# Block 1's expert weights in a place of their own, early gathers for the last stage, and w_out scaled on ScalarE

## The edit

Block 1's weights go to `w1_next`, at the place that `win_sb` takes afterwards, and are copied right after block 0's rows. For this the first blocks stand ahead of the loops of VectorE and TensorE. `yab` and `x2` move to places that hold no experts' weights, GpSimd waits for the stored blocks instead of the last block's first layer, and the load of `win_sb` waits for block 1's first layer. ScalarE scales `wout_sb` in eight instructions, GpSimd no longer does.

```diff
@@ -108,14 +108,15 @@
         cursor[0] = routing_at + 3 * F * 4 - 1024
         assert cursor[0] <= 229344, cursor[0]
 
-        yab = at("yab", [P, 2, 2, DM], F32, w1_at + 10240)
+        yab = at("yab", [P, 2, 2, DM], F32, w1_at + 81920)
         e_sb = at("e_sb", [P, F], F32, w1_at + 16384)
         u_sb = at("u_sb", [P, F], F32, w1_at + 20480)
-        x2 = at("x2", [P, DG], F32, w1_at + 24576)
-        win_sb = at("win_sb", [P, W1_TILE, HALF], F32, w1_at + 98304 - 12288)
+        x2 = at("x2", [P, DG], F32, xg_at + DG * 4)
+        win_sb = at("win_sb", [P, W1_TILE, HALF], F32, w1_at + 98304 - 10240)
         wout_sb = at("wout_sb", [P, FT, DM], F32, w1_at + 32768)
 
         w1_now = at("w1_now", [P, W1_TILE, HALF], F32, routing_at)
+        w1_next = at("w1_next", [P, W1_TILE, HALF], F32, w1_at + 98304 - 10240)
         features = at("features", [P, 2, FT, P], F32, hidden_at)
 
         keep = cursor[0]
@@ -397,7 +398,7 @@
                 sp.wait_ge(w2_in[e], 16)
                 sp.sem_inc(expert_ready, 1)
 
-            sp.wait_ge(y_zeroed, 16 * UNREAD)
+            sp.wait_ge(b_hidden, 4 + R)
             for k in range(KF):
                 sp.dma_start(win_sb[:, 2 * k:2 * k + 2],
                              w_in[k * P:(k + 1) * P].rearrange("p (a n) -> p a n", a=2)).then_inc(win_in, 16)
@@ -504,8 +505,11 @@
                 ).then_inc(gathered[b % 2], 16)
 
 
-            pool.wait_ge(b_hidden, 2 * NBLK + R)
             pool.wait_ge(table_ready, 3)
+
+
+            for u in range(2):
+                pool.wait_ge(y_out[u], 16 * ((NBLK - UNREAD + 1 - u) // 2) + 16)
 
             def blocks_of(t):
 
@@ -538,10 +542,6 @@
             pool.sem_inc(s_rs, R)
             for t in range(LEAD):
                 gather_y(t)
-            pool.wait_ge(wout_in, 16)
-            pool.wait_ge(small_in, 32)
-            pool.tensor_tensor(wout_sb[:], wout_sb[:], g_sb[:].unsqueeze(2).broadcast_to([P, FT, DM]),
-                               ALU.mult).then_inc(wout_scaled, 1)
             for t in range(NT):
                 if t + LEAD < NT:
                     gather_y(t + LEAD)
@@ -658,6 +658,11 @@
                                ).then_inc(s_osb, 1)
 
 
+            act.wait_ge(wout_in, 16)
+            act.wait_ge(small_in, 32)
+            for k in range(FT):
+                last = act.activation(wout_sb[:, k], wout_sb[:, k], ACT.Copy, scale=g_sb[:, k:k + 1])
+            last.then_inc(wout_scaled, 1)
             softmax(0, 0)
             square(0)
             with act.Fori(0, NT // 2 - 2) as i:
@@ -888,19 +893,20 @@
             def copy_block(b, u):
                 copy_xT(b, u, b_turned, b_xT)
 
-            def admit(b):
+            def admit(b, place):
 
                 e = dve.value_load(block_expert[0:1, ds(b, 1)], min_val=0, max_val=E - 1)
                 dve.wait_ge(expert_ready, e + 1)
-                dve.wait_ge(b_hidden, 2 * b + R)
+                if place is w1_now:
+                    dve.wait_ge(b_hidden, 2 * b + R)
                 for n in range(2):
                     tiles = slice(0, 2 * KF) if n else slice(2 * KF, W1_TILE)
                     w = w1_sb[:, ds(e, 1), tiles]
-                    last = dve.tensor_copy(w1_now[:, tiles], w.rearrange("p o a n -> p (o a) n"))
+                    last = dve.tensor_copy(place[:, tiles], w.rearrange("p o a n -> p (o a) n"))
                 last.then_inc(expert_here, 1)
 
             dve.wait_ge(y_zeroed, 16 * UNREAD)
-            admit(0)
+            admit(0, w1_now)
 
 
 
@@ -916,11 +922,18 @@
                               ).then_inc(table_ready, 1)
 
             copy_block(0, 0)
-            with dve.Fori(0, (NBLK - 1) // 2) as i:
+
+            dve.wait_ge(table_ready, 3)
+            admit(1, w1_next)
+            copy_block(1, 1)
+            admit(2, w1_now)
+
+            dve.wait_ge(b_hidden, 2 + R)
+            copy_block(2, 0)
+            with dve.Fori(0, (NBLK - 3) // 2) as i:
                 for u in range(2):
-                    b = i * 2 + 1 + u
-                    admit(b)
-
+                    b = i * 2 + 3 + u
+                    admit(b, w1_now)
                     copy_block(b, 1 - u)
 
 
@@ -928,6 +941,7 @@
 
                 dve.wait_ge(s_part, done(t))
                 dve.wait_ge(s_turned, done(t - 1))
+                dve.wait_ge(b_turned, done(NBLK - 2))
                 dve.scalar_tensor_tensor(out=x2[:, 0:DM], in0=yab[:, u, 1], scalar=top_w[:, 1, ds(t, 1)],
                                          in1=yab[:, u, 0], op0=ALU.mult, op1=ALU.add)
                 dve.scalar_tensor_tensor(out=x2[:, DM:DG], in0=yab[:, u, 1, TAIL:DM],
@@ -1164,7 +1178,7 @@
                                          weights[rows, q * QUART:(q + 1) * QUART], start=(q == 0), stop=False)
                 return last
 
-            def first_layer(b, u):
+            def first_layer(b, u, place=w1_now):
 
                 pe.wait_ge(expert_here, done(b))
                 pe.wait_ge(b_xT, done(b))
@@ -1172,12 +1186,12 @@
                 for j in range(4):
                     for n in range(2):
                         rows = slice(ODD_TAIL * n, ODD_TAIL * (n + 1))
-                        pe.matmul(hidden[n][:, j], w1_now[rows, 2 * KF, j * P:(j + 1) * P], xT[rows, u, KF],
+                        pe.matmul(hidden[n][:, j], place[rows, 2 * KF, j * P:(j + 1) * P], xT[rows, u, KF],
                                   start=(j == 0), stop=False)
                 for n in range(2):
                     for j in range(4):
                         for k in range(KF):
-                            last = pe.matmul(hidden[n][:, j], w1_now[:, 2 * k + n, j * P:(j + 1) * P],
+                            last = pe.matmul(hidden[n][:, j], place[:, 2 * k + n, j * P:(j + 1) * P],
                                              xT[:, u, k], start=False, stop=(j == 3 and k == KF - 1))
                     last.then_inc(b_hidden, 1)
 
@@ -1195,14 +1209,20 @@
             turn_block(0, 0, 0)
             first_layer(0, 0)
             turn_block(1, 1, 0)
-            with pe.Fori(0, (NBLK - 3) // 2) as i:
+            first_layer(1, 1, w1_next)
+            turn_block(2, 0, 1)
+            second_layer(0, 0)
+            with pe.Fori(0, (NBLK - 5) // 2) as i:
                 b = i * 2
-                first_layer(b + 1, 1)
-                turn_block(b + 2, 0, i + 1)
-                second_layer(b, 0)
                 first_layer(b + 2, 0)
                 turn_block(b + 3, 1, i + 1)
                 second_layer(b + 1, 1)
+                first_layer(b + 3, 1)
+                turn_block(b + 4, 0, i + 2)
+                second_layer(b + 2, 0)
+            first_layer(NBLK - 3, 0)
+            turn_block(NBLK - 2, 1, (NBLK - 3) // 2)
+            second_layer(NBLK - 4, 1)
             first_layer(NBLK - 2, 1)
             turn_block(NBLK - 1, 0, (NBLK - 1) // 2)
             second_layer(NBLK - 3, 0)
```

## What the kernel has to compute

```python
logits = x @ w_gate
noisy_logits = logits + np.log1p(np.exp(x @ w_noise)) * noise
top2 = np.argpartition(-noisy_logits, 2, axis=1)[:, :2]      # 2 of 8 experts per token
...                                                         # top2_w: softmax of the two
for e in range(E):
    for k in range(2):
        mask = top2[:, k] == e
        h = np.maximum(x[mask] @ w1[e], 0.0)                # 320 -> 1024
        out[mask] += top2_w[mask, k, None] * (h @ w2[e])    # 1024 -> 320
...
h = x @ w_in                                                # 320 -> 1024
e = np.exp(h - np.max(h, axis=-1, keepdims=True))
solu = h * (e / (np.sum(e, axis=-1, keepdims=True) + 1e-09))
mu = np.mean(solu, axis=-1, keepdims=True)
var = np.mean((solu - mu) ** 2, axis=-1, keepdims=True)
return ((solu - mu) / np.sqrt(var + 1e-06) * g_ln) @ w_out  # 1024 -> 320
```

## Where the time went without the edit

| what | value |
|---|---|
| time, median of 3 runs | 547.23 us (545.9 to 548.59) |
| the profiled execution, its own time | 545.34 us |
| its span | 543.6 us |
| TensorE busy (PE) | 503.4 us (93%) |
| VectorE (DVE), ScalarE (ACT), GpSimd (POOL) busy | 229.8, 133.6, 131.3 us |
| PE busy, 125 to 405 us (blocks) | 280.00 of 280.00 us |
| PE busy, 405 to 445 us (the change to the last stage) | 36.09 of 40.00 us |
| ScalarE, 128x320 activation from SBUF to SBUF (L638), mean | 549 ns |
| ScalarE, copy of the last block's result (L621) | 0.42 us from 411.53 us |
| ScalarE, first softmax (L645) | from 423.16 us |

### One profiled run, no edit

The page is one execution under the profiler, slowest core; times in us unless marked ns, Lnnn a source line. Parts: engine busy times, 40 slices in busy tenths (PEclk is TensorE's granted clock), DMA queues, the critical chain, the costliest instruction groups (busy, mean ns, idle before and its releaser), DMA issues.

```text
span 543.6 us, 9910 instructions
## 1 busy us (share of the span) xinstructions
PE 503.4 (93%) x3479; PEld 396.1 (73%) x3480; DVE 229.8 (42%) x470; ACT 133.6 (25%) x281; POOL 131.3 (24%) x126
## 2 busy tenths in 40 slices
PE   2999994279999999999999999999997999999997
PEld 1899994268788887878888787888874566666665
DVE  6398886841212122121212212121207657657663
ACT  3455643001111121111112111111210223323341
POOL 2455440231212112121212212121027213213100
PEclk9999998599999999999999999999998999999999
DMA  6867753666777771111010111101033111211101
GB/s 210 282 203 253 251 163 119 219 194 221 247 236 249 231 249 55 39 41 39 27 53 27 41 39 41 39 27 53 12 122 96 38 36 48 60 36 48 37 13 37
DMA packets 33221, 60.19 MB, mean 111 GB/s; under 512 B 5600, under 2 KB 22336, under 8 KB 33072
## 3 DMA queue, kind: packets, MB, share of 16 engines
q1 hardware_dynamic: 24768, 42.72, 24.3%
q0 software_dynamic: 3136, 10.03, 6.6%
q10 hardware_dynamic: 5296, 7.17, 3.8%
HBM read 49.96 MB, written 9.95 MB: 110 GB/s over the span
## 4 chain that ended last, share of the span: by engine, by line
PE 87%; DVE 6%; issue 2%; DMA 2%; ACT 1%; POOL 1%; DVEq 0%; POOLq 0%; SPq 0%; ACTq 0%
PE ps_y L1191 25%; PE ps_a L1180 10%; PE ps_lr L1180 10%; PE ps_y L1240 10%; PE ps_y L1117 4%; PE ps_lr L1226 4%; PE ps_a L1226 4%; PE ps_lr L1175 3%; PE ps_a L1175 3%; PE ps_t L1147 3%; PE ps_a L1088 2%; PE ps_b L1249 2%; PE ps_lr L1073 2%; PE ps_b L1097 2%; DMA w_sb<-w 1%
## 5 line engine op out<-in xcount | busy, mean ns | idle before, releaser
L899 DVE COPY w_now<-w_sb 128x512 f32 (+1 forms) x62 | 48.5, 823 | 220.9 <-PE ps_lr L1180 109.8
L1191 PE MATMUL ps_y<-w_sb,features 128*128 x496 | 138.7, 433 | 0.6 <-ACT y_sb L621 0.6
L1191 PEld LDWEIGHTS ps_y<-w_sb,features 128*128 128x128 f32 x496 | 91.8, 190 | 35.5 <-issue 1.1
L501 POOL DMA_INDIRECT xg<-x_dram,token_idx x31 | 57.5, 1854 | 214.4 <-PE ps_t L1147 210.2
L1180 PE MATMUL ps_a<-xT,w_now 128*128 128x128 f32 x512 | 61.4, 278 | 0.0
L1180 PEld LDWEIGHTS ps_a<-xT,w_now 128*128 128x128 f32 x512 | 58.4, 192 | 1.9
L1180 PE MATMUL ps_lr<-xT,w_now 128*128 128x128 f32 x480 | 57.6, 278 | 0.0
L1180 PEld LDWEIGHTS ps_lr<-xT,w_now 128*128 128x128 f32 x480 | 54.7, 192 | 1.8
L1240 PE MATMUL ps_y<-wout_sb,hT 128*128 128x320 f32 x192 | 53.8, 433 | 0.9 <-DVE hT L997 0.9
L1240 PEld LDWEIGHTS ps_y<-wout_sb,hT 128*128 128x128 f32 x192 | 35.6, 190 | 15.1 <-issue 1.1
L621 ACT COPY y_sb<-ps_y 128x320 f32<-128x320 f32 x31 | 13.2, 425 | 126.8 <-PE ps_y L1191 126.8
(11 more groups left out here) (175 smaller groups left out, 546.0 us busy)
## 6 DMA issues: line engine op xcount, KB each, us to landing
w_sb<-w SPq DMA_DIRECT2D x8, 1280.0 KB, 6.3
w_sb<-w SPq DMA_DIRECT2D x16, 512.0 KB, 4.5
mb_sb<-m_dram SPq DMA_DIRECT2D x12, 512.0 KB, 5.5
y_dram<-y_sb ACTq DMA_DIRECT2D x31, 160.0 KB, 1.8
kvo_sb<-kvo SPq DMA_DIRECT2D x12, 324.0 KB
qk_sb<-qk SPq DMA_DIRECT2D x24, 160.0 KB
w_sb<-w SPq DMA_DIRECT2D x16, 128.0 KB, 5.4
gate_o<-og ACTq DMA_DIRECT2D x1, 1920.0 KB, 8.4
```

The costliest lines, as they stand in the source:

```text
L501: pool.indirect_dma_start(out=xg[:, b % 2], out_offset=None, in_=x_dram, in_offset=bass.IndirectOffsetOnAxis(ap=token_idx[:, b:b + 1], axis=0)
L899: last = dve.tensor_copy(w1_now[:, tiles], w.rearrange("p o a n -> p (o a) n"))
L1191: last = pe.matmul(ps_y[:, 0:DM], features[:, u, k], w.rearrange("p o n -> p (o n)"), start=(k == 0), stop=(k == FT - 1))
```

## Forecast, written ahead of the run

TensorE was taken to bound the kernel at both edges. The first edge gives 1.3 us, the second 4.4 us (2.62, 1.6 and 0.2), in all 5.7 us: 547.2 becomes 541.5 us, range 539.8 to 543.8.

## Timing with the edit

The kernel now needs 1.1% less time.

| | kernel before | kernel after |
|---|---|---|
| time, median (lowest to highest), timed beside each other | 546.57 us (543.16 to 548.59) | 539.96 us (539.54 to 540.78) |
| ratio after to before, 95% interval | | 0.9894 [0.9861, 0.9927] |
| span of the profiled execution | 543.6 us | 538.0 us |

The change makes the kernel 1.06% faster, 5.8 us of 546.57 by the ratio. (The 547.23 us shown above are the median of the three runs of before that there were at first; a fourth came with this comparison.)

What follows compares the result with a forecast made beforehand.

Steps and rivals of the forecast that it cites:

- The first edge: Between block 0's and block 1's products: copying block 1's weights during block 0's products cuts TensorE's 2.01 us idle, gaining 1.3 us.
- The wait before the second tile's turn: Last stage: TensorE's 2.62 us wait behind VectorE's second sum goes, through earlier gathers and GpSimd no longer scaling.
- The slow clock behind the wait: Second turn and four products after it: without idle time the clock stays up, giving 1.6 us (products) and 0.2 us (turn).
- ScalarE's scalings: Eight w_out scalings, 0.55 us each, take 4.4 us behind the last block copy at 412.0 us; they fit before first softmax.
- the earlier gathers: Last stage: they let the second sum run as soon as VectorE is free, helping remove the 2.62 us wait.

## Review

### Why the prediction was right

The forecast was 541.5 us (539.8 to 543.8), 5.7 us less than 547.2. Measured were 539.96 us, and by the ratio of runs beside each other 5.8 us less. That the two gains agree to 0.1 us is in part luck: the interval of the ratio spans 4.0 to 7.6 us, and the kernel before itself ranges from 543.16 to 548.59 us. In the traces the spans differ by 5.60 us.

The main cause: GpSimd no longer scales `w_out` while VectorE sums the last stage's second tile. That gives 4.40 of the 5.60 us by which the spans of the two traces differ. I measure that stretch of the last stage by the way: the time on TensorE from the end of the first tile's turn to the first `w_in` product of the third tile. With ScalarE's scaling as the only change it fell from 17.22 to 12.82 us, exactly as in the whole change; timed, that change alone gave 543.20 us against 545.62. Point by point (a turn is TensorE's transposing of a tile, block 1 the second block of the experts):

- **The first edge, from block 0 to block 1, said to give 1.3 us** by taking the weight copy (1.56 us) out of the line between block 0's and block 1's products. Right: TensorE's wait fell from 2.01 to 0.74 us. That the profile named the expert's load as the releaser of the copy was a coincidence in time; the copy now runs 5 us earlier.
- **The cost that the sum left out.** The wait of 2.01 us before block 1's products carries a second price in some executions: of the five profiled executions that keep it, three have a slow clock behind it (the 16 products take 1.96 to 2.08 us instead of 1.16) and lose about 1.6 us; the profile that I read was one of the other two. All five profiled executions with the new place, with a wait of 0.74 us, kept full clock (1.16 us). That the place saves the 1.6 us as well is not shown, though: the three with the slow clock began block 0 at 116.74 to 117.05 us, the two others at 114.39 and 114.42 us, and none with the new place began it later than 115.00 us. What differs may be the late start and not the wait. Timed alone, the place gave about 1.4 us (0.0 to 2.8), which fits the 1.3 us of the wait but is too wide to tell whether there is more.
- **The wait before the second tile's turn, said to lose 2.62 us.** Right, and the mechanism, only suspected, is shown: GpSimd's scaling keeps VectorE out. The tail of VectorE's second sum is 0.28 us of work and took 4.91 us, until GpSimd was done. With GpSimd's scaling cut into eight back-to-back pieces it still took 5.88 us; with the same pieces and a pause between them, 1.16 us. The Trainium skill, "SBUF — State Buffer", section "Who interferes with whom", says that a VectorE instruction with two SBUF inputs contends with a GpSimd instruction that reads SBUF, that the port pair they share is an exclusive lock, and, of VectorE's two-port modes, that whoever issues first holds the pair for the whole instruction. The trace agrees that one engine shuts the other out. It goes further in two points: the record of VectorE's tail starts at 413.22 us, ahead of GpSimd's at 413.56, and still the tail is what waits, so the recorded start does not tell who came first; and over back-to-back instructions VectorE was shut out for the whole row of them, 5.45 us, not for one of about 0.7 us (5.45 / 8).
- **The slow clock behind the wait, said to give 1.6 and 0.2 us.** Right: 3.44 - 1.88 = 1.56 us in four products and 0.73 - 0.49 = 0.24 us in the turn. With VectorE as slow as before and TensorE kept busy by products that nobody needs, the four products took 1.88 us too and the way lost 1.58 us. The 4.40 us of the way split the same: from the first turn to the second it takes 4.07 us instead of 6.86, which is the wait, 2.79 us, and from the second turn to the third tile 9.24 instead of 10.85, which is the clock, 1.61 us.
- **ScalarE's scalings, said to take 4.4 us and to fit** before the first softmax. They fit with room: they took 3.73 us, and ScalarE then waited 2.87 us for VectorE.
- **The step that was wrong: that the earlier gathers help.** I wrote that they let the sum run as soon as VectorE is free, as one of two reasons why the 2.62 us would go. With ScalarE scaling and late gathers the way is 12.83 us and the time 540.16 us, against 12.82 us and 540.57 us with early ones: the second sum is held by the order of VectorE's work, behind the copy of the first turned tile, and its rows were there in any case. The early gathers would have sufficed by themselves, for another reason: GpSimd then scales earlier. With them, and GpSimd scaling from 408.07 to 412.53 us, the way was 12.83 us as well (one execution, 540.28 us). Either part does the job, and the second adds nothing.

What stays open: timed alone, ScalarE's scaling gave a ratio of 0.9959 [0.9934, 0.9985], about 2.2 us, and the place 0.9975 [0.9949, 1.0], about 1.4 us, together 3.6 us, while both without the early gathers gave 0.9894 [0.9862, 0.9925], about 5.8 us. With intervals of well over 1 us to either side for each of the three, the difference of 2.2 us can be chance. The stages in the traces add up, and the rest lies outside them: in what comes before block 0, where the profiled executions start it anywhere from 113.97 to 117.05 us, in the clock at block 1, and in the time outside the span. That is 2.2 to 2.3 us in all 14 executions in which ScalarE scales behind late gathers, against 1.7 to 1.8 us in the others; the cause is open. Whether a coupling makes the parts less than the whole was not settled.

### What to carry to other kernels

Before a long GpSimd instruction on SBUF is placed "where GpSimd is idle", look at what VectorE does at that time: if the next step of TensorE hangs on a VectorE instruction from SBUF, the GpSimd work belongs earlier, on ScalarE, or, as the weaker choice, in pieces with real pauses between them (the way took 13.98 us with them, against 12.82 us on ScalarE). A short wait of TensorE costs more than its length where the clock falls behind it, so read the products after it as well as the wait, and in more than one execution. When some executions differ from the others in where a stage begins, compare only those that begin it alike. When two parts of a change each clear the same wait, try each alone before crediting both.

### What the runs showed of the hardware that was not expected

- Cutting a GpSimd instruction into back-to-back pieces did not let VectorE in: 5.88 us for a tail of 0.28 us of work, against 4.91 us with one instruction and 1.16 us with pauses between the pieces.
- VectorE's copy out of PSUM took its usual 0.56 us in the middle of GpSimd's scaling, while its scaling from SBUF to SBUF, issued next, took 1.05 us instead of 0.38 and ended 0.18 us behind GpSimd.
- The same wait of 2.01 us was followed by full clock in two profiled executions and by a slower one in three, at a price of about 1.6 us. The three were those that began block 0 over 2 us later. Behind waits of 0.74 us it was not seen, but there no profiled execution began that late.
- All 14 executions in which ScalarE scaled behind late gathers were 2.2 to 2.3 us longer than their spans; the others were 1.7 to 1.8 us longer. The cause is open.
